# Turning the gathered token tiles of a last matrix stage: 128 x 128 on TensorE, or 32 x 32 on VectorE after a gather by column quarters

## The chip, the cores and the metric

One core of a Trainium2 chip runs the whole program. The metric is device time in microseconds (us) of one execution. PE is TensorE, DVE VectorE, ACT ScalarE, POOL GpSimd and SP SyncE. ACT, POOL and SP also issue DMAs.

## The reference

Three parts follow each other. Attention of 4 x 8 heads over 576 positions gives `x` with 2304 tokens of 512 numbers. A mixture of 8 experts sends each token through one expert. The last part, the one that is changed, is dense:

```python
def _moe2_ref(x, w1, w2, w3, w_out):            # x 2304 x 512, w1..w3 512 x 768, w_out 768 x 512
    h = np.maximum(np.maximum(x @ w1, x @ w2), x @ w3)
    return (h @ w_out).astype(np.float32)
```

Each row of `x` that enters it is the expert's row times the token's gate.

## The kernel before

The experts work on 25 tiles of 128 slots (`SLOT_TILES`), sorted by expert. PE makes the hidden rows of a tile (L1498), turns them (L1516) and makes its result (L1532). DVE copies the result to `y` (`y_out`, L1733), and SP stores it to `result_rows` in DRAM (`store`, L1281). While tiles 16 to 20 run, `inversion` (L1770) works out on DVE, with one set of products on PE, three tables for the tokens: the row of `result_rows` that a token has (`slot_row_of`), its gate (`gate_of`) and its row in the output (`out_row_of`). They count up the semaphore `tables_made`.

The last stage takes the 2304 tokens in 18 tiles of 128, in 6 blocks (`BLOCKS`) of 3 tiles (`JT`). Every engine runs a list of instructions written out by hand; semaphores tie them together. Within block b:

- POOL gathers the rows of a tile by an indirect DMA, one row of 512 numbers to each partition (`y_gather`, L1342), into `y_rows`, which has room for two blocks. `y_gather(0)` stands ahead of POOL's last weight work, `y_gather(1)` behind it, then comes one long subtraction for `w_out` (L1361), and then, for each block, `y_gather(b + 2)` and the three scatters of the output (`put_out`, L1350).
- ACT multiplies the rows by their gates (`scale`, L1420), between the third and the fourth of its six copies of the block before.
- PE turns a tile by four 128 x 128 transposes (`turn_y`, L1560). For blocks 1 to 5 it turns two tiles ahead of the output of the block before and one tile behind that output's first tile.
- DVE takes each turned tile from PSUM as a near part and a rest (`yT_out`, L1816 and L1818), so that a product is made of three passes of a reduced format.
- PE makes the hidden columns (`last_hidden`, L1577): 6 column groups f x 3 matrices x 4 chunks x 3 passes = 216 products of 384 columns. It starts when all three tiles of the block are in `yT` (semaphore `yT_done`).
- For each f, ACT copies the first of the three products to SBUF (`copies`, L1428; in block 0 DVE does it for the first three), and DVE takes the maximum with the second (L1830) and the third (L1833) and splits it in near part (L1837) and rest (L1839) of `u`. DVE's list is `maxima(b)`, then `yT_out(b + 1)`.
- PE makes the output (`last_output`, L1594): 3 tiles x 6 f x 3 passes = 54 products of 512 columns. It begins when f = 4 of `u` is done, and needs f = 5 after 15 products. ACT copies it from PSUM (`outputs`, L1435).

The order on PE is:

```python
for b in range(BLOCKS):
    last_hidden(b)
    if b + 1 < BLOCKS:
        turn_y(b + 1, range(2))
        last_output(b, range(1))
        turn_y(b + 1, range(2, JT))
        last_output(b, range(1, JT))
    else:
        last_output(b, range(JT))
```

Of the kernel before, what the change touches and what calls it, by code (L numbers as in the profile page):

```python
# [16 lines left out]
ALU = mybir.AluOpType  # L17
# [4 lines left out]
I32 = mybir.dt.int32  # L22
# [212 lines left out]
def lay_out(inputs):  # L235

    arrays = {name: np.ascontiguousarray(inputs[name]) for name in _INS}

    def by_dimension(a):
        return a.reshape(PAIRS, 2, HEADS, SEQ, DH).transpose(0, 2, 1, 4, 3)

    turned = by_dimension(arrays["q"])
    queries = np.zeros((PAIRS, HEADS, 2, DH, FULL * P + 2 * REM), np.float32)
    queries[..., :FULL * P] = turned[..., :FULL * P]
    for b in range(2):  # L250
        queries[:, :, b, :, FULL * P + b * REM:FULL * P + (b + 1) * REM] = turned[:, :, b, :, FULL * P:]
# [7 lines left out]
    arrays["v"] = np.ascontiguousarray(values).reshape(PAIRS, HEADS, HIDDEN, 2 * KEY_BLOCKS * DH)  # L259
    return arrays  # L260

# [792 lines left out]
def routing_constants():  # L1054
# [12 lines left out]
        "sign": row(1 - 2 * (e % 2)),  # L1067
        "out_row": out_rows() - ID_SHIFT,
    }
    at, n = {}, 0  # L1070
# [42 lines left out]
def build_moe(nc, sem, w, inputs, x_tok, x_tok_at, stage, stage_in, x_dram, x_stored, x_rows, slots, slots_at, near_done, w1_done, w2_done, far,  # L1113
# [8 lines left out]

    numbers_dram = nc.inline_tensor(np.broadcast_to(np.arange(P, dtype=np.float16)[None, :, None], (P, P, T)).copy(), name="numbers").ap()
    with ExitStack() as ctx:
        sb, over = area(nc, base), area(nc, base)
# [33 lines left out]
        compact = kept("compact", [P, TC], I32)  # L1159
        out_row_of, slot_row_of = (kept(name, [P, TC], I32) for name in ("out_row_of", "slot_row_of"))  # L1160
        gate_of = kept("gate_of", [P, TC])
        assert kept.end[0] <= inputs["const_at"] + 4 * inputs["at"]["ones"].stop
# [50 lines left out]
        LANES_C, WAYS_C = 5, 17  # L1213
        gathered = [sem(f"y_gathered{n}") for n in range(2)]
        scaled, y_turned, yT_near, yT_done = sem("y_scaled"), sem("y_turned"), sem("yT_near"), sem("yT_done")
        u_filled, u_copied, u_max2, u_max3 = sem("u_filled"), sem("u_copied"), sem("u_max2"), sem("u_max3")
# [8 lines left out]

        INVERT_AT = X_ROWS

        def c(name):
# [32 lines left out]

        def row_table(t):
            return slot_row_of[:, t:t + 1] if t < TC else route["row"][:, t:t + 1]

        def gate_table(t):
            return gate_of[:, t:t + 1] if t < TC else route["gate"][:, t:t + 1]

        def early_loads(sp, o_filled):
# [7 lines left out]
        def sync_part(sp):  # L1276
# [7 lines left out]

            with sp.Fori(0, PAIRS_OF_TILES) as it:
                for r in range(2):
                    store(2 * it + r, r)
            store(SLOT_TILES - 1, 0)
            sp.wait_ge(w1_done, HALF_LOADS * (E + 2))
# [12 lines left out]
        def gpsimd_part(pool):  # L1302
# [49 lines left out]

            pool.wait_ge(tables_made, 3)
            y_gather(0)
            for part in range(3):
                rests(E, part)
            y_gather(1)
            pool.wait_ge(wo_near, 1)
# [11 lines left out]
        def scalar_part(act):  # L1370
# [45 lines left out]
            def scale(b):  # L1416
                act.wait_ge(gathered[b % 2], 16 * JT * (b // 2 + 1))
                for j in range(JT):
                    t, n = b * JT + j, b % 2 * JT + j
                    nc.scalar.activation(y_rows[n], y_rows[n], ACT.Copy, scale=gate_table(t)).then_inc(scaled, 1)  # L1420

# [15 lines left out]
            nears(E, 0, half_group(E, 1))  # L1437
            act.wait_ge(tables_made, 3)
            scale(0)
# [3 lines left out]
            act.wait_ge(tiles_done, SLOT_TILES)  # L1443
            nc.scalar.copy(wo[:, 0], ring[:, 0:KF2, :]).then_inc(wo_near, 1)
            for b in range(BLOCKS):
                if b:
                    copies(b, range(0, KF2 // 2))
                if b + 1 < BLOCKS:
                    scale(b + 1)
                copies(b, range(KF2 // 2, KF2))  # L1450
                outputs(b)

        def tensor_part(pe):
# [89 lines left out]

            def y_bank(b, j):
                return yT_ps[j if b == 0 else j % 2]

            def turn_y(b, tiles):
                for j in tiles:
                    t = b * JT + j
                    pe.wait_ge(scaled, t + 1)  # L1550
                    if b == 0 and j < 2:
                        pe.wait_ge(x_T_done, SLOT_TILES - 1 + j)
                    elif b == 0:
                        pe.wait_ge(tables_made, 3)
                    elif j == 2:
                        pe.wait_ge(yT_done, b * JT + 1)
                    else:
                        pe.wait_ge(yT_done, b * JT)
                    for d in range(KD):
                        last = nc.tensor.transpose(y_bank(b, j)[:, d * P:(d + 1) * P], y_rows[b % 2 * JT + j][:, d * P:(d + 1) * P],  # L1560
                                                   ident[:])
                    last.then_inc(y_turned, 1)
# [43 lines left out]
            for t in range(1, SLOT_TILES):  # L1606
# [18 lines left out]

# [4 lines left out]
        def vector_part(dve):  # L1630
# [139 lines left out]
            def inversion(step):  # L1770
# [28 lines left out]
                else:  # L1799
                    way = lambda n: ways_ps[:, n * TC:(n + 1) * TC]  # L1800
                    dve.wait_ge(ways_summed, 1)
                    nc.vector.tensor_scalar(out_row_of[:], way(0), float(ID_SHIFT), None, ALU.add).then_inc(tables_made, 1)
                    nc.vector.tensor_scalar(slot_row_of[:], way(1), float(SLOT_SHIFT), None, ALU.add).then_inc(tables_made, 1)
# [4 lines left out]
                    nc.vector.scalar_tensor_tensor(gate_of[:], left[0][:], 1.0 / 4096, way(2), ALU.mult,  # L1808
                                                   ALU.add).then_inc(tables_made, 1)

            def yT_out(b):
                for j in range(JT):
                    near, rest = (yT[:, part, :, j * P:(j + 1) * P] for part in range(2))
                    turned_y = yT_ps[j if b == 0 else j % 2].rearrange("p (d i) -> p d i", i=P)
# [58 lines left out]
            for it in range(first_step, PAIRS_OF_TILES - 1):  # L1873
                for k in (1, 2):
                    x_out(it, k + 1)
                    relu(it, k)
                    if 2 * it + k in steps:
                        inversion(steps[2 * it + k])
                    y_out(it, k - 1)
                    h_out(it, k)  # L1880
# [119 lines left out]
```

## Time and profile before

| what | value |
|---|---|
| median of 3 runs | 942.52 us (940.28 to 944.61) |
| the profiled execution | 940.05 us, its span 938.3 us |
| PE busy | 883.4 us, 94% of the span |
| DVE, ACT, POOL busy | 57%, 36%, 35% |
| last stage, from the first L1577 to the end | 628.9 to about 935 us |

The span is what the profile shows from the first instruction to the last; the time of the run is a little longer. The chain of waits goes back from the last instruction to what released each step. The timeline lists an engine's instructions with their start, their duration and, in brackets, how long the engine had been idle and on whom it waited.

### The profile page before, as it was taken

What the parts mean: (1) busy time and instruction counts of PE and PEld (TensorE: products, weight loads), DVE (VectorE), ACT (ScalarE), POOL (GpSimd) and SP (SyncE); (2) the same over time, 40 slices, a digit from 0 to 9 for tenths busy, and PEclk for the clock granted to TensorE, in tenths of its full rate; (3) what the DMA queues carried; (4) which work ended last, traced back from release to release, by engine and by line L of the source; (5) the groups of instructions that cost most, each with busy time, mean ns of one, the idle gap of its engine ahead of it and who ended that gap; (6) DMA issues with size and microseconds to landing.
All of it is one profiled execution on the core that took longest, in us unless ns stands there. A gap on an engine that the chain in (4) does not pass through costs nothing.

```text
span 938.3 us, 24929 instructions
## 1 busy us (share of the span) xinstructions
PE 883.4 (94%) x9803; PEld 759.1 (81%) x9803; DVE 535.4 (57%) x1008; ACT 341.8 (36%) x750; POOL 329.4 (35%) x347
## 2 busy tenths in 40 slices
PE   6877899998998799999999999999999999999998
PEld 3456677777776588888888888889999999999997
DVE  7987889999995754444444764454424242323231
ACT  6975677787775233220002321242010101111000
POOL 0235545543431698540004662676210202010100
PEclk9978999999999899999999999999999999999999
DMA  4789688888775886530003551562110102000001
GB/s 156 268 237 250 182 202 228 219 228 227 183 179 188 286 270 208 168 112 24 23 23 101 160 189 48 161 194 104 57 45 12 57 1 68 1 34 1 34 1 34
DMA packets 70715, 121.13 MB, mean 129 GB/s; under 512 B 26648, under 2 KB 29992, under 8 KB 68600
## 3 DMA queue, kind: packets, MB, share of 16 engines
q1 hardware_dynamic: 46440, 74.04, 27.2%
q10 hardware_dynamic: 18784, 30.56, 10.9%
q0 software_dynamic: 5424, 15.58, 5.1%
q8 instruction: 49, 0.80, 0.4%
q14 instruction: 18, 0.15, 0.0%
HBM read 93.25 MB, written 26.90 MB: 128 GB/s over the span
## 4 chain that ended last, share of the span: by engine, by line
PE 73%; DVE 11%; issue 7%; POOL 3%; ACT 2%; DMA 1%; DVEq 1%; ACTq 0%; POOLq 0%
PE moe_banks L1577 24%; PE moe_banks L1498 14%; PE moe_banks L1532 13%; PE moe_banks L1594 8%; PE o_ps L679 5%; DVE hid L153 4%; DVE pT L791 3%; PE s_ps L643 3%; DVE probs L779 2%; PE moe_banks L1516 2%; POOL slots L1306 2%; PE moe_banks L1480 1%; DMA x_behind<-x_rows_by_tile,source 1%; ACT x_tok L874 1%; PE s_ps L635 1%
## 5 line engine op out<-in xcount | busy, mean ns | idle before, releaser
L1306 POOL TENSOR_TENSOR slots<-x_tok,slots 128x512 fp32r<-128x512 f32 (+1 forms) x116 | 140.8, 1253 | 152.7 <-ACT slots L1397 152.5
L1577 PE MATMUL moe_banks<-yT,slots 128*128 128x384 f32 x1080 | 193.1, 334 | 0.0
L1577 PEld LDWEIGHTS moe_banks<-yT,slots 128*128 128x128 f32 x1080 | 187.9, 188 | 0.5
L1397 ACT CAST slots<-x_tok 128x512 fp32r<-128x512 f32 (+1 forms) x116 | 67.7, 602 | 239.6 <-PE moe_banks L1498 124.2
L1498 PE MATMUL moe_banks<-slots,xT 128*128 x600 | 145.6, 399 | 0.6 <-issue 0.6
L1532 PE MATMUL moe_banks<-slots,hT 128*128 x600 | 140.4, 390 | 1.1 <-POOL slots L1306 0.6
L1532 PEld LDWEIGHTS moe_banks<-slots,hT 128*128 128x128 f32 x600 | 112.5, 188 | 25.0 <-issue 1.7
L1498 PEld LDWEIGHTS moe_banks<-slots,xT 128*128 128x128 f32 x600 | 112.4, 191 | 24.1 <-issue 1.0
L833 ACT ACTIVATE probs<-probs,negmax 128x576 f32<-128x576 f32 x144 | 111.1, 772 | 57.1 <-DVE negmax L779 55.9
L779 DVE CUSTOM_DVE_ANT_0 probs<-s_ps,bias 128x576 f32<-128x576 f32 x144 | 103.5, 752 | 23.0 <-PE s_ps L643 15.6
L679 PE MATMUL o_ps<-pT,v_raw 32*64 32x160 f32 (+1 forms) x4608 | 98.0, 295 | 13.2 <-issue 6.2
L791 DVE STREAM_TRANSPOSE pT<-probs 128x576 f32<-128x576 f32 x144 | 104.0, 757 | 0.0
L679 PEld LDWEIGHTS o_ps<-pT,v_raw 32*64 32x64 f32 x4608 | 79.1, 131 | 25.3 <-issue 23.7
L1830 DVE TENSOR_TENSOR best<-best,moe_banks 128x384 f32<-128x384 f32 x36 | 19.9, 554 | 132.0 <-PE moe_banks L1577 128.0
L1350 POOL DMA_INDIRECT out<-o,out_row_of x15 | 14.7, 982 | 198.7 <-ACT o L1435 198.7
L643 PE MATMUL s_ps<-kT,qT 64*128 64x288 f32 x720 | 65.8, 316 | 13.7 <-DVE negmax L779 12.1
L536 POOL TENSOR_TENSOR kT<-k_raw,kT 128x576 fp32r<-128x576 f32 x16 | 28.1, 1757 | 139.1 <-ACT kT L839 139.1
L1594 PE MATMUL moe_banks<-wo,u 128*128 128x512 f32 x324 | 76.5, 393 | 0.0
L643 PEld LDWEIGHTS s_ps<-kT,qT 64*128 64x128 f32 x720 | 51.5, 191 | 28.9 <-issue 14.6
L1428 ACT COPY best<-moe_banks 128x384 f32<-128x384 f32 x33 | 15.8, 479 | 152.8 <-PE moe_banks L1577 152.7
L1733 DVE COPY y<-moe_banks 128x512 f32<-128x512 f32 x25 | 17.3, 691 | 92.9 <-PE moe_banks L1532 92.9
L1594 PEld LDWEIGHTS moe_banks<-wo,u 128*128 128x128 f32 x324 | 60.1, 188 | 12.2
(186 smaller groups left out, 1015.6 us busy)
## 6 DMA issues: line engine op xcount, KB each, us to landing
x_tok<-in_moe_w ACTq DMA_DIRECT2D x96, 256.0 KB, 3.1
v_raw<-in_v SPq DMA_DIRECT2D x64, 288.0 KB, 5.5
bias_table<-staged SPq DMA_DIRECT2D x36, 296.0 KB, 3.1
bias<-bias_table SPq DMA_DIRECT2D x32, 288.0 KB, 5.5
result_rows<-y SPq DMA_DIRECT2D x25, 256.0 KB, 2.2
q_raw<-in_q SPq DMA_DIRECT2D x16, 320.0 KB, 3.8
k_raw<-in_k SPq DMA_DIRECT2D x16, 288.0 KB, 3.0
x_tok<-in_moe_w ACTq DMA_DIRECT2D x24, 192.0 KB, 2.5
```

The costliest lines, as they stand in the source:

```text
L153: last = nc.vector.tensor_scalar(hid[:, s % RING, q, 0:n], both[:, 0:n], scale[:, u:u + 1], nb1[:], ALU.mult, ALU.max)
L643: last = nc.tensor.matmul(s_ps[:, slot, half, 0:HALF], qT[u][a][lanes, s * P:(s + 1) * P], kT[u][c][lanes, keys], start=(n == 0), stop=ends)
L679: last = nc.tensor.matmul(o_ps[b * DH:(b + 1) * DH, a, columns], v_raw[u][lanes, b, c, :], pT[u][lanes, tiles, c * HIDDEN:(c + 1) * HIDDEN ...
L779: nc.vector.tensor_tensor_reduce(probs[:, step, b * SEQ:(b + 1) * SEQ].rearrange("p (a j) -> p a j", a=2), s_ps[:, slot, :, 0:HALF], bias[ ...
L791: nc.vector.transpose(pT[u][:, turned_tile(s, b), :], probs[:, step, b * SEQ:(b + 1) * SEQ]).then_inc(turned, 1)
L833: nc.scalar.activation(row, row, ACT.Exp, bias=negmax[:, 2 * step + b:2 * step + b + 1], scale=-1.0, accum_out=sums[:, u, tile:tile + 1]). ...
L1306: nc.gpsimd.tensor_tensor(rest, raw(n, rows), near.bitcast(F32), ALU.subtract).then_inc(part_done(e, part)[0], 1)
L1397: nc.scalar.copy(near, raw(n, rows)).then_inc(near_done, 1)
L1498: return nc.tensor.matmul(h_ps[:, side, :], xT[t % 2][:, a, d * P:(d + 1) * P], weights(parity, b, d * FF + side * BANK), start=first, sto ...
L1532: last = nc.tensor.matmul(y_ps, hT[:, a, f * P:(f + 1) * P], weights(parity, b, 2 * PER_W + f * MODEL), start=(f == 0 and n == 0), stop=(f ...
L1577: last = nc.tensor.matmul(u_ps[m], final_weight(far, slots, m, d, a, f), yT[:, c, d, :], start=(d == 0 and k == 0), stop=(d == KD - 1 and ...
L1594: last = nc.tensor.matmul(o_ps[j], u[:, c, f, j * P:(j + 1) * P], wo[:, a, f, :], start=(f == 0 and k == 0), stop=(f == KF2 - 1 and k == 2))
```

## The change

From block 1 on, a tile is gathered in four indirect DMAs instead of one. Gather g fetches, for the 32 tokens 32 g to 32 g + 31 of the tile, the four column quarters of each row; quarter a goes to partitions 32 a to 32 a + 31. DVE then turns the 128 x 512 tile in one instruction that turns each 32 x 32 square by itself, into PSUM; since the squares already lie in the right quadrant, this is the turned tile, with the 512 dimensions in another order. `w1`, `w2` and `w3` are put in that order on the host. PE has no transposes left for blocks 1 to 5. `yT_out` reads PSUM in runs of 32 numbers, in the order of the chunks.

The table for the gathers is per partition and gather, so the row numbers and gates go through DRAM: SP writes them out ahead of storing tile 20, reads them back by quarters ahead of storing tile 21, and DVE works out the row numbers (times 4, plus the quarter) at tile 22. Block 0 is still gathered by whole rows into the first half of `y_rows`; ACT scales it into the second half, with the columns in the new order, and PE turns it. `y_gather(1)` therefore waits until PE has turned block 0.

ACT scales a tile of blocks 1 to 5 in four pieces of 128 columns, each with its own gate column, and does all this behind the six copies of the block before (in block 0, behind the last three).

```diff
             sp.wait_ge(tables_made, ALL_MADE)
+            sp.dma_start(tables_dram, by_token[:].rearrange("p n t -> p (n t)")).then_inc(tables_sent, 16)
+            for t in range(TABLES_AT, SLOT_TILES):
+                if t == TABLES_AT + 1:
+                    sp.wait_ge(tables_sent, 16)
+                    for a in range(QUADRANTS):
+                        sp.dma_start(by_quarter[a * HIDDEN:(a + 1) * HIDDEN].rearrange("i g n t -> i g (n t)"),
+                                     tables_dram.rearrange("(g i) x -> i g x", i=HIDDEN)).then_inc(tables_back, 16)
+                store(t, t % 2)
...
-                    if b >= 2:
-                        pool.wait_ge(y_turned, t - 2 * JT + 1)
-                    nc.gpsimd.indirect_dma_start(y_rows[n], None, result_dram[0:(m + 1) * P, :],
-                                                 bass.IndirectOffsetOnAxis(ap=row_table(t), axis=0))\
-                        .then_inc(gathered[b % 2], 16)
+                    if b:
+                        pool.wait_ge(y_turned, JT if b == 1 else t - 2 * JT + 1)
...
+                    quarters = result_dram[0:(m + 1) * P, :].rearrange("s (a e) -> (s a) e", a=QUADRANTS)
+                    for g in range(QUADRANTS):
+                        nc.gpsimd.indirect_dma_start(y_rows[n][:, g * P:(g + 1) * P], None, quarters,
+                                                     bass.IndirectOffsetOnAxis(ap=rows_of[:, g, t:t + 1], axis=0))\
+                            .then_inc(gathered[b % 2], 16)
...
+                    for g in range(QUADRANTS):
+                        part = y_rows[n][:, g * P:(g + 1) * P]
+                        last = nc.scalar.activation(part, part, ACT.Copy, scale=by_quarter[:, g, 1, t:t + 1])
+                    last.then_inc(scaled, 1)
...
             for b in range(BLOCKS):
-                if b:
-                    copies(b, range(0, KF2 // 2))
+                copies(b, range(KF2 // 2 if b == 0 else 0, KF2))
                 if b + 1 < BLOCKS:
                     scale(b + 1)
-                copies(b, range(KF2 // 2, KF2))
                 outputs(b)
...
-            turn_y(0, range(JT))
+            turn_first_y()
             result(SLOT_TILES - 1, True)
             for b in range(BLOCKS):
                 last_hidden(b)
-                if b + 1 < BLOCKS:
-                    turn_y(b + 1, range(2))
-                    last_output(b, range(1))
-                    turn_y(b + 1, range(2, JT))
-                    last_output(b, range(1, JT))
-                else:
-                    last_output(b, range(JT))
+                last_output(b, range(JT))
...
             def yT_out(b):
...
+                        near, rest = (part.rearrange("p c (g i) -> p c g i", g=QUADRANTS) for part in (near, rest))
+                        turned_y = yT_ps[t % 2].rearrange("p (g c i) -> p c g i", g=QUADRANTS, c=KD)
+                        dve.wait_ge(scaled, t + 1)
+                        dve.wait_ge(yT_done, t - 1)
+                        nc.vector.transpose(yT_ps[t % 2], y_rows[b % 2 * JT + j]).then_inc(y_turned, 1)
                     dve.wait_ge(y_turned, b * JT + (j + 1))
```

Not shown: the order of the weights on the host, three more small instructions in the last step of `inversion` (`ALL_MADE` is 6 where it was 3), and the one of DVE at tile 22.

## Rows read from the trace of the kernel before

**Rows 1.** The page: busy time of PE, its share, its instructions.
```profile
PE 883.4 (94%) x9803; PEld 759.1 (81%) x9803; DVE 535.4 (57%) x1008; ACT 341.8 (36%) x750; POOL 329.4 (35%) x347
```

**Rows 2.** The chain of waits, blocks 1 and 5: start, duration, line, count.
```profile
680.18 37.47 PE moe_banks L1577 x216
717.64 0.87 PE moe_banks L1560 x8
718.52 4.11 PE moe_banks L1594 x18
722.63 0.44 PE moe_banks L1560 x4
723.07 8.21 PE moe_banks L1594 x36
...
922.07 12.30 PE moe_banks L1594 x54
```

**Rows 3.** Timeline of DVE around the end of block 1's hidden columns.
```profile
712.49 0.56 DVE L1839 TENSOR_TENSOR u<-best,u 128x384 fp32r<-128x384 f32 x1
...
717.75 0.56 DVE L1833 TENSOR_TENSOR best<-best,moe_banks 128x384 f32<-128x384 f32 x1 [1.53 <-PE moe_banks L1577]
...
718.74 0.56 DVE L1839 TENSOR_TENSOR u<-best,u 128x384 fp32r<-128x384 f32 x1
...
719.93 0.69 DVE L1818 TENSOR_TENSOR yT<-moe_banks,yT 128x512 fp32r<-128x512 f32 x1
720.54 0.68 DVE L1816 CAST yT<-moe_banks 128x512 fp32r<-128x512 f32 x1
```

**Rows 4.** Instructions of lines L791 and L1818: ns min/median/max, first and last start.
```profile
L791 DVE STREAM_TRANSPOSE pT<-probs x144: 733/772/776, 59.3 to 281.9; 128x576 f32<-128x576 f32 x144
...
L1818 DVE TENSOR_TENSOR yT<-moe_banks,yT x18: 690/691/692, 624.8 to 877.2; 128x512 fp32r<-128x512 f32 x18
```

**Rows 5.** Timeline of ACT in block 1, and the instructions of L1420.
```profile
695.17 1.95 ACT L1420 ACTIVATE x_tok<-x_tok,gate_of 128x512 f32<-128x512 f32 x3
...
713.52 0.48 ACT L1428 COPY best<-moe_banks 128x384 f32<-128x384 f32 x1 [5.76 <-PE moe_banks L1577]
...
L1420 ACT ACTIVATE x_tok<-x_tok,gate_of x15: 706/717/727, 619.5 to 798.6; 128x512 f32<-128x512 f32 x15
```

**Rows 6.** Timeline of POOL in block 0: gathers of block 1, then `w_out`.
```profile
640.02 0.96 POOL L1342 DMA_INDIRECT x_tok<-result_rows,slot_row_of  x1
641.29 0.95 POOL L1342 DMA_INDIRECT x_tok<-result_rows,slot_row_of  x1 [0.30 <-issue]
...
651.14 6.84 POOL L1361 TENSOR_TENSOR wo<-x_tok,wo 128x3072 fp32r<-128x3072 f32 x1 [7.66 <-ACT wo L1444]
```

**Rows 7.** Timeline of POOL, 19 gathers at the start of the experts.
```profile
309.64 1.37 POOL L1316 DMA_INDIRECT x_more<-x_rows_by_tile,source  x1 [0.31 <-issue]
...
329.56 0.94 POOL L1316 DMA_INDIRECT x_behind<-x_rows_by_tile,source  x1 [0.30 <-issue]
```

**Rows 8.** Timelines of DVE and PE in block 0, and the instructions of L1837.
```profile
654.75 3.45 DVE L1837 CAST u<-best 128x384 fp32r<-128x384 f32 x1
...
658.71 0.55 DVE L1830 TENSOR_TENSOR best<-best,moe_banks 128x384 f32<-128x384 f32 x1
...
660.13 5.36 PE L1577 MATMUL moe_banks<-yT,slots 128*128 128x384 f32 x30
...
L1837 DVE CAST u<-best x36: 359/359/3452, 636.0 to 922.8; 128x384 fp32r<-128x384 f32 x36
```

**Rows 9.** Landing of the DMAs of L1342, then of L1283.
```profile
DMA to landing us min/median/max: 3.3/3.6/6.9
...
DMA to landing us min/median/max: 2.0/2.2/5.7
```

**Rows 10.** Timeline of DVE at tiles 20 and 22.
```profile
572.04 0.69 DVE L1733 COPY y<-moe_banks 128x512 f32<-128x512 f32 x1 [3.57 <-PE moe_banks L1532]
...
596.51 0.69 DVE L1733 COPY y<-moe_banks 128x512 f32<-128x512 f32 x1 [4.22 <-PE moe_banks L1532]
```

More of the change, by code:

```diff
@@ L259, in lay_out @@
     arrays["v"] = np.ascontiguousarray(values).reshape(PAIRS, HEADS, HIDDEN, 2 * KEY_BLOCKS * DH)
+    for name in ("moe2_w1", "moe2_w2", "moe2_w3"):
+        weight = arrays[name]
+        arrays[name] = np.ascontiguousarray(weight.reshape(QUADRANTS, KD, HIDDEN, FF2).transpose(1, 0, 2, 3)).reshape(weight.shape)
     return arrays
@@ L1068, in routing_constants @@
         "out_row": out_rows() - ID_SHIFT,
+        "quarter": np.arange(P)[:, None] // HIDDEN,
     }
@@ L1123, in build_moe @@
     numbers_dram = nc.inline_tensor(np.broadcast_to(np.arange(P, dtype=np.float16)[None, :, None], (P, P, T)).copy(), name="numbers").ap()
+    tables_dram = nc.dram_tensor("rows_and_gates", [P, 2 * T], F32).ap()
     with ExitStack() as ctx:
@@ L1159, in build_moe @@
         compact = kept("compact", [P, TC], I32)
-        out_row_of, slot_row_of = (kept(name, [P, TC], I32) for name in ("out_row_of", "slot_row_of"))
-        gate_of = kept("gate_of", [P, TC])
+        out_row_of = kept("out_row_of", [P, TC], I32)
+        by_token = kept("by_token", [P, 2, T])
+        by_quarter = kept("by_quarter", [P, QUADRANTS, 2, T])
+        rows_of = by_quarter[:, :, 0, :].bitcast(I32)
+        first_rows = kept("first_rows", [P, JT], I32)
         assert kept.end[0] <= inputs["const_at"] + 4 * inputs["at"]["ones"].stop
@@ L1226, in build_moe @@
         INVERT_AT = X_ROWS
+        TABLES_AT, ALL_MADE, ROWS_AT = INVERT_AT + 4, 6, INVERT_AT + 6
+        assert TABLES_AT % 2 == 0
         def c(name):
@@ L1260, in results_until @@
             return min(b * JT + JT - 1 + E - 1 + JT, SLOT_TILES - 1) if b < BLOCKS - 1 else SLOT_TILES - 1
[L1262 to L1266, printed above, removed]
         def early_loads(sp, o_filled):
@@ L1283, in store @@
                 sp.dma_start(result_dram[bass.ds(t * P, P), :], y[r][:]).then_inc(stored[r], 16)
-            with sp.Fori(0, PAIRS_OF_TILES) as it:
+            with sp.Fori(0, TABLES_AT // 2) as it:
                 for r in range(2):
                     store(2 * it + r, r)
-            store(SLOT_TILES - 1, 0)
+            sp.wait_ge(tables_made, ALL_MADE)
+            sp.dma_start(tables_dram, by_token[:].rearrange("p n t -> p (n t)")).then_inc(tables_sent, 16)
[6 more added lines that the diff above has]
+                store(t, t % 2)
             sp.wait_ge(w1_done, HALF_LOADS * (E + 2))
@@ L1339, in y_gather @@
                     t, n = b * JT + j, b % 2 * JT + j
-                    if b >= 2:
-                        pool.wait_ge(y_turned, t - 2 * JT + 1)
-                    nc.gpsimd.indirect_dma_start(y_rows[n], None, result_dram[0:(m + 1) * P, :],
-                                                 bass.IndirectOffsetOnAxis(ap=row_table(t), axis=0))\
-                        .then_inc(gathered[b % 2], 16)
+                    if b:
+                        pool.wait_ge(y_turned, JT if b == 1 else t - 2 * JT + 1)
+                    if b == 0:
+                        nc.gpsimd.indirect_dma_start(y_rows[n], None, result_dram[0:(m + 1) * P, :],
+                                                     bass.IndirectOffsetOnAxis(ap=first_rows[:, t:t + 1], axis=0))\
+                            .then_inc(gathered[0], 16)
+                        continue
+                    quarters = result_dram[0:(m + 1) * P, :].rearrange("s (a e) -> (s a) e", a=QUADRANTS)
[3 more added lines that the diff above has]
+                            .then_inc(gathered[b % 2], 16)
             def put_out(b):
@@ L1351, in put_out @@
                                                  o[:, j, :], None).then_inc(out_stored[j], 16)
-            pool.wait_ge(tables_made, 3)
+            pool.wait_ge(tables_made, ALL_MADE)
             y_gather(0)
@@ L1356, in gpsimd_part @@
                 rests(E, part)
+            pool.wait_ge(rows_made, 1)
             y_gather(1)
@@ L1416, in scale @@
             def scale(b):
-                act.wait_ge(gathered[b % 2], 16 * JT * (b // 2 + 1))
+                act.wait_ge(gathered[b % 2], 16 * JT * (QUADRANTS * (b // 2 + b % 2) + (b % 2 == 0)))
                 for j in range(JT):
                     t, n = b * JT + j, b % 2 * JT + j
-                    nc.scalar.activation(y_rows[n], y_rows[n], ACT.Copy, scale=gate_table(t)).then_inc(scaled, 1)
+                    if b == 0:
+                        nc.scalar.activation(y_rows[JT + j].rearrange("p (c a i) -> p a c i", a=QUADRANTS, c=KD),
+                                             y_rows[n].rearrange("p (a c i) -> p a c i", a=QUADRANTS, c=KD),
+                                             ACT.Copy, scale=by_token[:, 1, t:t + 1]).then_inc(scaled, 1)
+                        continue
+                    for g in range(QUADRANTS):
+                        part = y_rows[n][:, g * P:(g + 1) * P]
+                        last = nc.scalar.activation(part, part, ACT.Copy, scale=by_quarter[:, g, 1, t:t + 1])
+                    last.then_inc(scaled, 1)
             def copies(b, part):
@@ L1437, in scalar_part @@
             nears(E, 0, half_group(E, 1))
-            act.wait_ge(tables_made, 3)
+            act.wait_ge(tables_made, ALL_MADE)
             scale(0)
@@ L1542, in invert, with turn_first_y @@
                 last.then_inc(ways_summed, 1)
[L1544 to L1551, printed above, removed]
+            def turn_first_y():
+                for j in range(JT):
+                    pe.wait_ge(scaled, j + 1)
+                    if j < 2:
                         pe.wait_ge(x_T_done, SLOT_TILES - 1 + j)
[L1553 to L1556, printed above, removed]
                     else:
-                        pe.wait_ge(yT_done, b * JT)
+                        pe.wait_ge(tables_made, ALL_MADE)
                     for d in range(KD):
-                        last = nc.tensor.transpose(y_bank(b, j)[:, d * P:(d + 1) * P], y_rows[b % 2 * JT + j][:, d * P:(d + 1) * P],
-                                                   ident[:])
+                        last = nc.tensor.transpose(yT_ps[j][:, d * P:(d + 1) * P], y_rows[JT + j][:, d * P:(d + 1) * P], ident[:])
                     last.then_inc(y_turned, 1)
@@ L1802, in inversion @@
                     nc.vector.tensor_scalar(out_row_of[:], way(0), float(ID_SHIFT), None, ALU.add).then_inc(tables_made, 1)
-                    nc.vector.tensor_scalar(slot_row_of[:], way(1), float(SLOT_SHIFT), None, ALU.add).then_inc(tables_made, 1)
+                    nc.vector.tensor_scalar(first_rows[:], way(1)[:, 0:JT], float(SLOT_SHIFT), None, ALU.add).then_inc(tables_made, 1)
+                    nc.vector.tensor_scalar(by_token[:, 0, 0:TC], way(1), float(SLOT_SHIFT), None, ALU.add).then_inc(tables_made, 1)
+                    nc.vector.tensor_scalar(by_token[:, 0, TC:], route["row"][:, TC:], 0.0, None, ALU.add).then_inc(tables_made, 1)
+                    nc.vector.tensor_copy(by_token[:, 1, TC:], route["gate"][:, TC:]).then_inc(tables_made, 1)
                     nc.vector.tensor_scalar(left[1][:], way(4), 1.0 / 4096, None, ALU.mult).then_inc(inverted, 1)
@@ L1807, in inversion, with rows_by_quarter @@
                     dve.wait_ge(inverted, WAYS_C + 2)
-                    nc.vector.scalar_tensor_tensor(gate_of[:], left[0][:], 1.0 / 4096, way(2), ALU.mult,
+                    nc.vector.scalar_tensor_tensor(by_token[:, 1, 0:TC], left[0][:], 1.0 / 4096, way(2), ALU.mult,
                                                    ALU.add).then_inc(tables_made, 1)
+            def rows_by_quarter():
+                dve.wait_ge(tables_back, 16 * QUADRANTS)
+                nc.vector.scalar_tensor_tensor(rows_of, by_quarter[:, :, 0, :], float(QUADRANTS),
+                                               c("quarter").unsqueeze(1).broadcast_to([P, QUADRANTS, T]), ALU.mult,
+                                               ALU.add).then_inc(rows_made, 1)
             def yT_out(b):
                 for j in range(JT):
+                    t = b * JT + j
                     near, rest = (yT[:, part, :, j * P:(j + 1) * P] for part in range(2))
-                    turned_y = yT_ps[j if b == 0 else j % 2].rearrange("p (d i) -> p d i", i=P)
+                    if b == 0:
+                        turned_y = yT_ps[j].rearrange("p (d i) -> p d i", i=P)
+                    else:
+                        near, rest = (part.rearrange("p c (g i) -> p c g i", g=QUADRANTS) for part in (near, rest))
[3 more added lines that the diff above has]
+                        nc.vector.transpose(yT_ps[t % 2], y_rows[b % 2 * JT + j]).then_inc(y_turned, 1)
                     dve.wait_ge(y_turned, b * JT + (j + 1))
@@ L1878, in vector_part @@
                         inversion(steps[2 * it + k])
+                    if 2 * it + k == ROWS_AT:
+                        rows_by_quarter()
                     y_out(it, k - 1)
```

2 lines of the change are left out of this document (added).

## The prediction

> **What bounds the kernel now.** I read the page first: PE is busy for 94% of the span, no other engine for 60% [rows 1]. The chain of waits says what that means for the last stage: from block 0's first hidden column to the last output it is PE's own instructions back to back, with no other engine between them [rows 2]. So in this stage the end moves by what PE has to do, unless a new wait comes in. The reader should see the two L1560 rows in block 1: 0.87 + 0.44 = 1.31 us in which PE turns the next block's tiles. Block 5, which has nothing to turn, goes straight from its hidden columns into 54 output products in 12.30 us, where block 1 needs 4.11 + 8.21 = 12.32 us [rows 2].
>
> Then I read the timelines of DVE, ACT and POOL around two places: an ordinary block boundary, and block 0, where POOL still has work to do. Below, T is the end of a block's hidden columns on PE; in block 1 it is 717.64 us [rows 2].
>
> **The change part by part.**
>
> *PE.* Sixty transposes go, 12 in each of 5 boundaries: 5 x 1.31 = 6.55 us. By the other reckoning, block 1's period is 37.47 + 0.87 + 4.11 + 0.44 + 8.21 = 51.10 us and block 5's, without turning, 37.47 + 12.30 = 49.77 us: 1.33 us each, 6.65 in all [rows 2]. I take 6.6 us. Block 0's own 12 transposes stay.
>
> *Does PE find its next operand without the filler?* The 8 transposes gave DVE 0.87 us before the output. The output begins when f = 4 of `u` is done: 712.49 + 0.56 = 713.05, 4.6 us before T [rows 3]. It needs f = 5 after 15 products of 12.30/54 = 0.228 us, at T + 3.4; DVE has it at 718.74 + 0.56 = 719.30 = T + 1.7 [rows 2, 3]. 1.7 us to spare: nothing. Without that cover each boundary would pay what is missing.
>
> *DVE takes the turning.* Behind `maxima(b)` it now runs, for each of three tiles, a 32 x 32 turn of 128 x 512, a cast and a subtraction. For the turn the nearest row is L791, 0.77 us for 576 columns from SBUF to SBUF; below it stands 512/576 of its shortest, 0.65 us, above it 0.78 [rows 4]. I take 0.77, since the output in PSUM is not seen. Cast and subtraction take 0.68 and 0.69 us now; a cast begins 0.61 us after a subtraction did, and for the cast, whose end the subtraction has to see, I count 0.72 [rows 3, 4]. The new order in PSUM, runs of 32, is not seen either; below, the same 0.69; above, I let it double. So DVE is done at T + 1.7 + 3 x (0.77 + 0.72 + 0.61) = T + 8.0, or with doubling at T + 1.7 + 3 x (0.77 + 2 x 1.38) = T + 12.3. PE asks for `yT` when the output ends, at T + 12.3. Hidden by the output on both bounds, with 4.3 us to spare on the value I take; 15 turns of 0.77 = 11.6 us of DVE work would lie open without it. Behind DVE's new waits for `scaled` stands only `maxima(b + 1)`, which can't begin before PE's next block.
>
> *ACT.* The scaling moves behind the copy of f = 5, which ends at 713.52 + 0.48 = 714.0, T - 3.6 [rows 5]. Three whole tiles take 1.95 us. Twelve pieces take from 1.95 us (cost by columns) to 12 x 0.72 = 8.6 us (each piece as long as a whole tile); between them, the 128 x 384 copy at 0.48 puts a quarter nearer to 0.3 than to 0.72, so some 4 us: the first tile at T - 2.3, the last at T + 0.4. DVE wants them at T + 1.7, T + 3.8 and T + 5.9; at the upper bound they come at T - 0.7, T + 2.2 and T + 5.0. Hidden either way. Behind it on ACT waits `outputs(b)`, whose first tile is ready at T + 4.1 and which nobody needs before the next block. In block 0 the copy of f = 3 no longer stands behind a scaling.
>
> *POOL and its queue.* Twelve indirect DMAs a block instead of three. They were issued every 1.25 us, 0.95 busy and 0.30 of issue; in a run of 19 at the start of the experts the pace holds to the last, with one at 1.37 + 0.31 = 1.68 us [rows 6, 7]. A gather still has 128 rows, one to a partition, now of 512 bytes. Value taken 1.25, bounds 1.25 and 1.68: 15 to 20 us a block, inside a block of about 50. They land 3.6 us after their issue, 6.9 at worst [rows 9], while the rows are scaled a block later. `put_out(0)`, which stands behind `y_gather(2)`, comes later; the tiles that it stores are overwritten only a block later.
>
> *Block 0* is where POOL's order counts. `y_gather(1)` begins at 640.02; 12 x 1.25 us put its end, and the start of the `w_out` subtraction (now 651.14), at 655.1, so that it ends at 655.1 + 6.84 = 662.0, before the output at block 0's T = 717.64 - 51.10 = 666.5. At 1.68 us it would be 660.3 and 667.2. But a DVE instruction stands in its way: while that subtraction runs, the cast of f = 3 takes 3.45 us instead of 0.36, and comes free as POOL ends at 657.98 [rows 6, 8]. Now the cast at 654.75 gets through, and the subtraction behind it, due at 655.15, meets POOL's. If it is held to 662.0, it ends at 662.6, the maximum with the second product of f = 4 at 663.1, and PE, which wants that for f = 5 at 660.13 + 2.08 = 662.2, waits 0.9 us. If it gets in first, nothing. At 1.68 us a gather the cast of f = 4 is held to 667.2 instead, `u` is done at 668.1, and the output begins 1.6 us late. So 0 to 1.6 us; I take 0.5.
>
> The Trainium skill, "SBUF — State Buffer", section "Who interferes with whom", says that the port pair which VectorE shares with GpSimd is locked for a whole instruction, and that a VectorE instruction with two SBUF inputs contends with a GpSimd one that reads SBUF. The 3.45 us agree for a cast; for a subtraction held that long no run here shows it. By the page block 0 would pay the whole 0.9 and the sum would be 5.7.
>
> *The tables, scale(0), SP.* SP's write follows the storing of tile 19 (copied to 572.7), its four reads that of tile 20 (halfway to 596.51, about 585) [rows 10]. SP's stores land in 2.2 us, 5.7 at worst [rows 9], so the tables are back by 592 or so, when DVE asks for them at tile 22; its next work there comes at 596.51 after an idle 4.22 us, and at tile 20 the three more small instructions stand before 3.57 us of idle time [rows 10]. Nothing, and at worst a few tenths of a microsecond. `scale(0)` keeps three instructions of 128 x 512 in another order; I cost it at nothing, and if it took twice as long, that would be 1.95 us more once [rows 5], ahead of POOL's weights for block 0.
>
> **Sum.** 6.6 - 0.5 = 6.1 us off the profiled execution: 940.05 - 6.1 = 933.95, a ratio of 0.9935. The profiled run lies 2.5 us below the median shown; on the median, 942.52 x 0.9935 = 936.4 us.
>
> **Rivals.**
>
> *VectorE's turning lies open (slower).* All of it runs between T + 1.7 and the end of the output at T + 12.3, so it decides once cast and subtraction in the new order take over 1.38 us each, twice today's. At three times, 2.07 us, DVE ends at 1.7 + 3 x (0.77 + 4.14) = T + 16.4: 4.1 us open in 5 boundaries, 20.5 - 6.1, some 14 us slower: 957. It speaks for it that no row shows reads of PSUM in such runs; against it that L791 and the casts cost by the column. 6%.
>
> The Trainium skill, "VectorE: DVE Perf Modes", section "Rules for kernel authors", gives a 128 x 128 transpose to TensorE where PSUM is a fit destination. The rows agree on the price, 0.44 us a tile on PE and about 0.77 on DVE, and by the page, if the turning were what the end waits for, the change would cost 15 x 0.33 = 5 us.
>
> *The gathers hold up `w_out`.* Quarters may cost POOL more than whole rows. From 1.64 us each the subtraction ends after T of block 0; at 2.0 it ends at 671.0, PE waits about 4.5 us once, and 2 us of the gain remain: 940.4. At 2.2 the gain is gone. Against it: the pace of 19 in a row. 8%.
>
> *The freed time turns into a wait at the same place.* The transposes covered 1.31 us of every boundary; if the splitting of f = 5 comes out 3 us later than the rows have it, PE waits as long as it turned, and the time stays at 942.5. For it: DVE and PE meet there; against it: block 5 has no transposes and its 54 products show no gap. 10%.
>
> **How the numbers follow.** My forecast has the other 76%. I count 0.5%, 4.7 us, as about what a measurement of this kernel can tell from no change. A gain of 6.1 with single runs spread over 4.3 us falls below that in some 10 of the 76. Faster 0.66; same 0.10 + 0.10 + 0.06 = 0.26; slower 0.06 + 0.02 = 0.08. The likeliest case alone spans a gain of 5.0 to 6.65 us, 935.9 to 937.5, with 2 us of spread 934 to 939.5. The range reaches from 932.5 to 941, taking in the gathers' case and most of the third.
>
> **What would show it.** L1560 with 12 instructions left, all in block 0; block periods of 49.8 us, with PE free of waits at every boundary; L791's neighbour on DVE at 0.7 to 0.8 us and the last subtraction at about T + 8; scaled tiles ahead of T + 1.7; gathers still 1.25 us apart; in block 0 the `w_out` subtraction at about 655 to 662 and a DVE instruction held beside it. A wait of PE for `yT` at the block starts, or a gather pace over 1.64 us, would make it wrong.

## The result, and the profile after

The changed kernel takes 937.13 us (median of 15 runs, 935.68 to 940.59), the kernel before 943.59 us in the same session (15 runs). The ratio is 0.9941, with a 95% interval of 0.9927 to 0.9954: 5.6 us faster, between 4.3 and 6.9. Forecast were 6.1 us and a ratio of 0.9935. The profiled execution of the changed kernel took 936.44 us, its span is 934.6 us.

The chain of waits in the last stage of the changed kernel (start, duration, line, count; L1596 is what was L1577, L1613 what was L1594):

```profile
631.39 25.00 PE moe_banks L1596 x144
...
656.48 0.56 DVE best L1864
...
657.07 7.10 DVE u L1868
...
664.66 0.56 DVE best L1861
...
665.27 4.43 PE moe_banks L1596 x24
669.70 12.28 PE moe_banks L1613 x54
681.98 37.46 PE moe_banks L1596 x216
719.45 12.28 PE moe_banks L1613 x54
731.73 37.46 PE moe_banks L1596 x216
...
918.43 12.30 PE moe_banks L1613 x54
```

From block 1 on the chain is PE alone, as in [rows 2], and the two L1560 rows of each block are gone: the period is 731.73 - 681.98 = 49.75 us instead of 51.10. In block 0 something new stands in it: after 144 of its 216 hidden products the chain goes over DVE, with 7.10 us in one cast, before it comes back to PE. Block 0's hidden columns end at 669.70, 38.31 us after they began, instead of 37.47.

The stage as a whole takes 918.43 + 12.30 - 631.39 = 299.34 us. The chain of the kernel before has block 0 begin with this row, and it ends with the last one of [rows 2], so the stage took 922.07 + 12.30 - 629.07 = 305.30 us:

```profile
629.07 37.47 PE moe_banks L1577 x216
```

So 5.96 us went. In the parts it is 5 x (51.10 - 49.75) = 6.75, less 0.84 in block 0, which makes 5.91; the rest is rounding of the periods.

The timeline of DVE at the end of block 1 (T = 719.45):

```profile
720.54 0.56 DVE L1870 TENSOR_TENSOR u<-best,u 128x384 fp32r<-128x384 f32 x1
721.01 0.72 DVE L1845 STREAM_TRANSPOSE moe_banks<-x_tok 128x512 f32<-128x512 f32 x1
721.77 0.69 DVE L1847 CAST yT<-moe_banks 128x512 fp32r<-128x512 f32 x1
...
726.66 0.69 DVE L1849 TENSOR_TENSOR yT<-moe_banks,yT 128x512 fp32r<-128x512 f32 x1
```

The splitting of f = 5 ends at T + 1.65, the three tiles are done at 727.35 = T + 7.9, and PE asks for them at 731.73 = T + 12.3. The turn takes 0.72 us, and the cast that reads PSUM in runs of 32 takes 0.69, hardly more than the 0.68 of [rows 3].

ACT and POOL beside it:

```profile
715.32 0.48 ACT L1457 COPY best<-moe_banks 128x384 f32<-128x384 f32 x1 [5.76 <-PE moe_banks L1596]
715.70 3.62 ACT L1448 ACTIVATE x_tok<-x_tok,by_quarter 128x128 f32<-128x128 f32 x12
```

```profile
642.37 0.96 POOL L1362 DMA_INDIRECT x_tok<-result_rows,by_quarter  x1
...
656.12 0.94 POOL L1362 DMA_INDIRECT x_tok<-result_rows,by_quarter  x1 [0.30 <-issue]
657.08 6.84 POOL L1382 TENSOR_TENSOR wo<-x_tok,wo 128x3072 fp32r<-128x3072 f32 x1
```

Twelve pieces of scaling take 3.62 us and are done at T - 0.1. Twelve gathers of quarters are issued every 1.25 us, as whole rows were [rows 6, 7], and land in 2.5 us by the median of their issues:

```profile
DMA to landing us min/median/max: 2.4/2.5/3.6
```

That puts the subtraction for `w_out` at 657.08 to 663.92, and here is what it does to DVE and PE (two timelines, block 0):

```profile
657.07 7.09 DVE L1868 CAST u<-best 128x384 fp32r<-128x384 f32 x1
664.19 0.56 DVE L1870 TENSOR_TENSOR u<-best,u 128x384 fp32r<-128x384 f32 x1
664.66 0.55 DVE L1861 TENSOR_TENSOR best<-best,moe_banks 128x384 f32<-128x384 f32 x1
```

```profile
665.27 3.39 PE L1596 MATMUL moe_banks<-yT,slots 128*128 128x384 f32 x18 [0.57 <-DVE best L1861]
```

The cast of f = 3 and POOL's subtraction begin within 0.01 us of each other, and the cast comes free when POOL is done. The maximum of f = 4 (664.66), which PE needs for the second product of f = 5, comes late, and PE stands idle for 0.57 us.

### The profile page after: what moved, and what is told of

Its sections match the earlier page's. It is cut to its first block, busy times and chain, and to the rows that moved or that the text cites. A ratio compares the mean times of both kernels' runs of the same rounds, so it can differ in the third digit from the quotient of the medians.

```text
span 934.6 us, 24908 instructions
## 1 busy us (share of the span) xinstructions
PE 877.1 (94%) x9743; PEld 752.1 (80%) x9743; DVE 551.2 (59%) x1027; ACT 349.8 (37%) x795; POOL 372.4 (40%) x392
## 4 chain that ended last, share of the span: by engine, by line
PE 69%; DVE 13%; issue 7%; POOL 4%; DMA 3%; ACT 3%; DVEq 1%; ACTq 1%; POOLq 0%
PE moe_banks L1596 23%; PE moe_banks L1560 13%; PE moe_banks L1526 13%; PE moe_banks L1613 8%; PE o_ps L682 4%; DVE hid L153 4%; DVE pT L794 4%; PE s_ps L646 3%; POOL slots L1319 3%; DVE probs L782 2%; PE moe_banks L1544 2%; PE moe_banks L1508 1%; DMA x_behind<-x_rows_by_tile,source 1%; DMA x_rows_by_tile<-x_tok 1%; ACT x_tok L877 1%
## 5 line engine op out<-in xcount | busy, mean ns | idle before, releaser
L1596 PE MATMUL moe_banks<-yT,slots 128*128 128x384 f32 x1080 | 193.4, 334 | 0.6 <-DVE best L1861 0.6
L1596 PEld LDWEIGHTS moe_banks<-yT,slots 128*128 128x128 f32 x1080 | 187.9, 188 | 1.4 <-DVE best L1861 0.9
L1560 PE MATMUL moe_banks<-slots,hT 128*128 x600 | 140.4, 390 | 1.0 <-POOL slots L1319 0.6
L1560 PEld LDWEIGHTS moe_banks<-slots,hT 128*128 128x128 f32 x600 | 112.5, 188 | 25.0 <-issue 1.7
L1613 PE MATMUL moe_banks<-wo,u 128*128 128x512 f32 x324 | 74.7, 390 | 0.0
L1613 PEld LDWEIGHTS moe_banks<-wo,u 128*128 128x128 f32 x324 | 60.7, 188 | 12.4
```

The source lines that it names most:

```text
L1560: last = nc.tensor.matmul(y_ps, hT[:, a, f * P:(f + 1) * P], weights(parity, b, 2 * PER_W + f * MODEL), start=(f == 0 and n == 0), stop=(f ...
L1596: last = nc.tensor.matmul(u_ps[m], final_weight(far, slots, m, d, a, f), yT[:, c, d, :], start=(d == 0 and k == 0), stop=(d == KD - 1 and ...
L1613: last = nc.tensor.matmul(o_ps[j], u[:, c, f, j * P:(j + 1) * P], wo[:, a, f, :], start=(f == 0 and k == 0), stop=(f == KF2 - 1 and k == 2))
```

## The experiments

Each is compared with runs of the kernel before on the same chip. The ratio of the change itself is 0.994.

**1. One transpose of four (kernel before).** What are PE's transposes worth by themselves? Three of the four transposes of each tile of blocks 1 to 5 are left out.

```diff
-                    for d in range(KD):
+                    for d in range(KD if b == 0 else 1):
                         last = nc.tensor.transpose(y_bank(b, j)[:, d * P:(d + 1) * P], ...
```

> The kernel before, with one of the four transposes for each tile of blocks 1 to 5 left on TensorE; the other three quarters of these tiles are not turned. My theory: the time is TensorE's list alone, so 45 of the 60 transposes at 0.109 us go, 4.9 us, ratio to before 0.995, and the block period falls from 51.1 to 50.1 us. Rival: the transposes cover VectorE's splitting of u or the taking of yT, and PE waits where it used to turn; then the period stays at 51.1 us and the ratio at 1.000.

Ratio 0.9953 (0.9939 to 0.9967). Block 1 in its chain of waits:

```profile
683.50 37.47 PE moe_banks L1577 x216
720.97 0.22 PE moe_banks L1560 x2
721.18 4.13 PE moe_banks L1594 x18
725.32 0.11 PE moe_banks L1560
725.42 8.21 PE moe_banks L1594 x36
```

The period is 50.13 us, 0.97 less than before, and what is left of the turning is 0.33 of 1.31 us. No wait takes its place: what PE no longer has to do is the time that goes.

**2. VectorE turns twice, three times, five times (changed kernel).** How far does the output hide it? The edit shown is that for twice; for three and five times, `range(1)` and `1 * (t - JT)` have 2 and 4 in place of 1.

```diff
+        again = sem("turned_again")
...
+                        for n in range(1):
+                            nc.vector.transpose(yT_ps[t % 2], y_rows[b % 2 * JT + j]).then_inc(again, 1)
+                            dve.wait_ge(again, 1 * (t - JT) + n + 1)
                         nc.vector.transpose(yT_ps[t % 2], y_rows[b % 2 * JT + j]).then_inc(y_turned, 1)
```

> The changed kernel, with VectorE turning each tile of blocks 1 to 5 twice, 0.72 us more a tile. My theory: VectorE is done at T + 10.3 us instead of T + 7.9 and PE asks at T + 12.3, so the time is that of the change, ratio to before 0.994. Rival: VectorE's turning already sets the start of a block; then each of five boundaries pays 2.3 us, 11 us in all, ratio 1.006.

Ratio 0.9927 (0.9902 to 0.9952), and block periods of 49.75 us: 15 more turns cost nothing.

> The changed kernel, with VectorE turning each tile of blocks 1 to 5 three times. My theory: VectorE is done at T + 7.9 + 6 x 0.76 = T + 12.5, 0.2 us after PE asks, and PE then waits about 0.3 us at each of five boundaries with TensorE's clock left at 1.00: some 2 us more than the change. Rival: any wait of PE at a boundary brings the clock down as the five turns did; then each block also loses 1.5 to 3 us of its 37.5.

One run, 938.89 us, which by timing alone can't be told from the change. PE at the start of block 2, and the windows of its hidden columns (us, busy time and instructions of PE, PEld, DVE, ACT, POOL, granted clock, DMA share, GB/s):

```profile
732.42 5.47 PE L1597 MATMUL moe_banks<-yT,slots 128*128 128x384 f32 x30 [0.25 <-DVE yT L1853]
```

```profile
734.00:771.00 37.00, 37.00 (x214) 36.83 (x213) 11.41 (x23) 6.39 (x18) 11.41 (x13) 1.00 0.10 29
```

PE begins to wait, 0.25 us, where it was forecast, and the granted clock stays at 1.00. The block period is 732.42 - 682.15 = 50.27 us, 0.52 more than the change's, so a block loses 0.27 us beyond the wait; its 216 products take 37.7 us in the chain of waits instead of 37.5. Why is not shown.

> The changed kernel, with VectorE turning each tile of blocks 1 to 5 five times. My theory: VectorE is done at T + 7.9 + 12 x 0.78 = T + 17.3 us, 5.0 us after PE asks, at five boundaries: block periods of 54.8 us and 25 us in all, some 962 us. Rival: the 4.4 us that the trace shows as free on VectorE are not free, because ScalarE's output copies and GpSimd's gathers meet it there; then the loss is over 35 us.

One run, 973.45 us, a span of 971.7. The same place:

```profile
744.07 0.69 DVE L1853 TENSOR_TENSOR yT<-moe_banks,yT 128x512 fp32r<-128x512 f32 x1
```

```profile
744.82 5.43 PE L1597 MATMUL moe_banks<-yT,slots 128*128 128x384 f32 x17 [4.81 <-DVE yT L1853]
```

```profile
742.00:744.00 2.00, 0.00 (x0) 0.00 (x0) 1.93 (x3) 0.00 (x0) 1.52 (x2) 0.71 0.38 143
745.00:749.00 4.00, 4.00 (x13) 4.00 (x14) 0.00 (x0) 0.00 (x0) 3.09 (x4) 0.50 0.25 60
751.00:787.00 36.00, 36.00 (x206) 35.57 (x205) 12.74 (x25) 5.91 (x17) 5.07 (x5) 1.00 0.04 12
```

PE's wait is 4.81 us, near the 5.0 of the theory, and VectorE itself is not slower. Five such waits make 24 us, but the run is 36.3 us longer than the change. The rows show why: the granted clock falls while PE stands idle, PE begins the block at 0.50 of 2.4 GHz, the lower of the clock's two levels, and the row from 751 on shows 1.00 again. The 216 products take 39.1 to 40.4 us in the chain of waits instead of 37.5, 11.1 us over five blocks. Neither theory had that; the rival's sum came out, its reason did not.

**3. The scaling between the copies (changed kernel).** Does its place matter?

```diff
-                copies(b, range(KF2 // 2 if b == 0 else 0, KF2))
+                if b:
+                    copies(b, range(0, KF2 // 2))
                 if b + 1 < BLOCKS:
                     scale(b + 1)
+                copies(b, range(KF2 // 2, KF2))
```

> The changed kernel, with ScalarE's scaling put back between the third and the fourth copy of a block. My theory: in blocks 1 to 4 nothing changes, periods of 49.75 us, since ScalarE is idle 5.8 us between copies and the twelve pieces take 3.6. In block 0 the scaling waits for the last gather to land, at about 659.6 us, and the copy of f = 3 stands behind it: it comes at 663.2 instead of 652.6, PE waits 7 to 8 us in f = 4, and the whole is about as slow as before, ratio 1.000 to 1.002. Rival: the place of the scaling is of no importance, as the scaled tiles are early either way; then the ratio is that of the change, 0.994.

Ratio 1.0021 (1.0008 to 1.0034). ACT, then PE, in block 0:

```profile
662.60 3.61 ACT L1448 ACTIVATE x_tok<-x_tok,by_quarter 128x128 f32<-128x128 f32 x12 [6.13 <-DMA x_tok<-result_rows,by_quarter]
666.24 0.48 ACT L1457 COPY best<-moe_banks 128x384 f32<-128x384 f32 x1
```

```profile
666.77 7.02 PE L1598 MATMUL moe_banks<-yT,slots 128*128 128x384 f32 x30 [6.46 <-ACT best L1457]
```

Block 0 alone pays, since its twelve gathers land late and the copy stands behind the scaling that waits for them; from block 1 on the period is 49.75 us. The ratio is 0.008 above that of the change, 7.5 us: without the move of the scaling the whole gain would have gone into one wait.

**4. What holds PE in block 0 (changed kernel).** First the subtraction in six pieces.

```diff
-            nc.gpsimd.tensor_tensor(wo[:, 1], ring[:, 0:KF2, :], wo[:, 0].bitcast(F32), ALU.subtract).then_inc(wo_done, 1)
+            for f in range(KF2):
+                nc.gpsimd.tensor_tensor(wo[:, 1, f], ring[:, f, :], wo[:, 0, f].bitcast(F32), ALU.subtract).then_inc(wo_done, 1)
...
-                        pe.wait_ge(wo_done, 1)
+                        pe.wait_ge(wo_done, KF2)
```

> The changed kernel, with GpSimd's one subtraction of 128x3072 for w_out cut into six of 128x512, at the same place. My theory: block 0 loses 0.84 us because the cast of f = 3 on VectorE is held for 7.09 us, to the end of that one instruction. With pieces of about 1.2 us VectorE is held for no more than a piece at a time, about 1.2 us each for the cast and the subtraction, PE does not wait, and block 0's hidden columns take 37.5 us instead of 38.3; the run gets 0.8 us shorter, which is at the edge of what timing shows. Rival: the wait comes from something else in block 0 (ScalarE's copies standing behind the copy of w_out, or the twelve gathers on GpSimd's queue); then the hidden columns of block 0 still take 38.3 us.

Ratio 0.9947 (0.9927 to 0.9967), no better. DVE and POOL:

```profile
660.31 7.83 DVE L1869 CAST u<-best 128x384 fp32r<-128x384 f32 x1
```

```profile
660.38 7.53 POOL L1383 TENSOR_TENSOR wo<-x_tok,wo 128x512 fp32r<-128x512 f32 x6
```

My theory fell: the cast is held through all six instructions, and block 0's hidden columns take 39.05 us in the chain of waits, 0.74 more than in the change. The same pieces with a wait on the semaphore of the one before (`pool.wait_ge(wo_done, f)` ahead of each):

> The changed kernel, with the subtraction for w_out in six pieces, each of which waits for the end of the one before by a semaphore. In six pieces without waits the cast of f = 3 was held for 7.83 us, through all of them. Theory A: GpSimd keeps the port as long as its next instruction is already waiting at its engine; with a semaphore between them it lets go, the cast and the subtraction are held for one piece each, about 0.4 to 1.3 us, and block 0's hidden columns take 37.5 us. Theory B: VectorE gets the port only when GpSimd has no arithmetic left; then the cast is held for 7 to 8 us again and the hidden columns take 38.3.

Ratio 0.9926 (0.9912 to 0.9940). DVE, POOL and, in the chain of waits, block 0:

```profile
658.05 1.54 DVE L1870 CAST u<-best 128x384 fp32r<-128x384 f32 x1
659.63 1.52 DVE L1872 TENSOR_TENSOR u<-best,u 128x384 fp32r<-128x384 f32 x1
```

```profile
658.07 8.33 POOL L1384 TENSOR_TENSOR wo<-x_tok,wo 128x512 fp32r<-128x512 f32 x6
```

```profile
632.37 37.46 PE moe_banks L1598 x216
```

Cast and subtraction get in between, each held for about one piece (8.33 / 6 = 1.4 us), and PE does not wait, though POOL works 1.5 us longer than in the change. So it is POOL's arithmetic that holds DVE, and a gap at POOL decides when DVE gets in. That the next instruction already waiting at POOL is what keeps the port, theory A's wording, is argued from these two runs and not shown by itself.

The other way is to let the subtraction start earlier, ahead of the last four gathers:

```diff
-            def y_gather(b):
+            def y_gather(b, tiles=range(JT)):
...
-            y_gather(1)
+            y_gather(1, range(2))
             pool.wait_ge(wo_near, 1)
...
+            y_gather(1, range(2, JT))
             for b in range(BLOCKS):
```

> The changed kernel, with the subtraction for w_out on GpSimd moved ahead of the last four gathers of block 1, so that it runs at about 652.6 to 659.5 us instead of 657.1 to 663.9. My theory: the cast of f = 3 is held to 659.5 only, and the maximum of f = 4 is done before PE asks for it at 664.7; block 0's hidden columns take 37.5 us, and the last scaled tile is still there 3 us before VectorE wants it: 0.8 us shorter than the change. Rival: the later gathers make the scaled tiles late, and PE waits for yT at the start of block 1; then block 1 begins later and the gain is gone or turned round.

Ratio 0.9918 (0.9904 to 0.9933).

```profile
657.46 2.53 DVE L1869 CAST u<-best 128x384 fp32r<-128x384 f32 x1
```

```profile
631.78 37.46 PE moe_banks L1597 x216
669.24 12.28 PE moe_banks L1614 x54
```

The cast is held to 660.0 only, and PE's wait is gone; block 1 begins when the output ends, at 681.5, so the rival's late tiles did not come. This version was run once more beside the change itself:

> The kernel with the subtraction for w_out ahead of the last four gathers, once more and beside the change itself. My theory: 0.8 us shorter than the change by its trace, 7.4 us shorter than the kernel before, ratio 0.992. Rival: the earlier 0.9918 was the luck of those runs, and it stands at the change's 0.994.

> The changed kernel itself, once more. My theory: the first hidden column of the last stage begins somewhere between 629 and 636 us in every kernel of this study, with no relation to the change, and what the change gives is read from there to the end: 299.9 us. Rival: the change makes the stages ahead of it some 2 us longer; then its last stage begins at 631.4 or later again.

0.9921 (0.9907 to 0.9934) against 0.9930 (0.9916 to 0.9945) for the change. By the traces this version is 0.84 us faster than the change and 6.8 us faster than the kernel before in its last stage (the 7.4 expected above was too much); the timings lean the same way, but their intervals overlap, and timing alone does not tell the two apart.

**5. Does the change cost anything ahead of the last stage?** In the timelines of PE the changed kernel's stage began at 631.2 us, in the repeat at 634.1, the kernel before's at 628.9. The repeat does not part the two theories on it, as both allow for 634.1. So the kernel before was run again.

> The kernel before, once more, for one profile. In the traces so far the last stage begins at 628.9 and 632.8 us in the two kernels with the old tables, and from 631.2 to 635.3 us in those with the new ones. My theory: the start wanders from run to run and the change does not move it; then this one begins between 629 and 636, as likely above 631 as below. Rival: the new tables cost the stages ahead some 2 us; then it begins at about 629 again. From the first hidden column to the last output it takes 305.3 us either way.

It began at 630.5, and the stage took 305.3 us. With the old tables the starts are 628.9, 630.5 and 632.8, with the new ones 631.0 to 635.2 over ten traces. They overlap, and the means are about 2 us apart: the starts alone don't settle it, with only three of the old kind. The times of the runs say more. From the start of the stage to the end of the run it is 940.05 - 628.9 = 311.1 us and 941.70 - 630.5 = 311.2 in the two traces of the kernel before, and 936.44 - 631.2 = 305.2 and 939.32 - 634.1 = 305.2 in the two of the change. So an estimate for the medians of 943.59 and 937.13 us, if the rest of a run is as long as in these traces, has the stage begin at about 632.4 in the kernel before and 631.9 in the changed one: no sign of a cost ahead of it, and 628.9 was an early start. A loss of 2 us would also leave 4 us, a ratio of 0.9958, which lies outside the intervals of the change in both of its measurements and of the two turns; only the interval of the six pieces, 0.9927 to 0.9967, takes it in.

## Why the prediction was right, point by point

**PE's transposes.** 6.6 us were forecast; 6.75 went. Experiment 1 shows the same for a part: three quarters of the transposes left out, 0.97 of 1.31 us saved in a block.

**The next operand without the filler.** Forecast T + 1.7 for f = 5, measured T + 1.65. The third rival, a wait in the place of the turning, did not come: no block from 1 on has one.

**DVE's turning.** Forecast 0.77 us a turn and T + 8.0 in all, measured 0.72 and T + 7.9; the upper bound for reading PSUM in runs of 32 was far too high. Twice and three times the turning bracket the margin where the forecast has it, at 4.3 us. The Trainium skill, "VectorE: DVE Perf Modes", section "Rules for kernel authors", gives a 128 x 128 transpose to TensorE. TensorE is quicker at it here too, 0.44 us a tile against 0.72, but its time was the scarce one.

**ACT.** Forecast some 4 us, measured 3.62, at no cost. That the copies no longer stand behind the scaling was mentioned in half a sentence and is worth some 7.5 us in block 0: without it the ratio is 1.002. That the gain depends on it stood in no term of the sum.

**POOL.** Forecast 1.25 us a gather, measured 1.25; the second rival fell.

**Block 0.** Forecast 0 to 1.6 us, 0.5 taken; measured 0.84. The path was right: a DVE instruction held to the end of POOL's subtraction makes the maximum late that PE wants. The instruction was not: I had the cast getting through, 0.35 us ahead of POOL, and the subtraction held, and it was the cast. That is not a matter of the 0.01 us by which the two met in the first trace. In all five traces that have the subtraction whole and in this place, the cast began 0.00 to 0.60 us ahead of it and was held to its end each time. The widest is that of the five turns, DVE and POOL:

```profile
658.27 7.68 DVE L1872 CAST u<-best 128x384 fp32r<-128x384 f32 x1
```

```profile
658.87 6.85 POOL L1383 TENSOR_TENSOR wo<-x_tok,wo 128x3072 fp32r<-128x3072 f32 x1
```

A cast of 0.36 us [rows 8] would have been over 0.24 us before POOL's subtraction began, as far as the profile's starts on POOL, which are rough, can be trusted. Why it did not get through stays open.

The Trainium skill, "SBUF — State Buffer", section "Who interferes with whom", has one side of the port pair blocked "for the whole instruction" of the other; with that the prediction came to 0.9, nearer than the 0.5 taken. The subtraction, with two SBUF inputs, is held as well, as the page says, for 1.52 us instead of 0.56 in experiment 4. But "for the whole instruction" was not enough there: six instructions on end held DVE for 7.83 us.

**Tables.** Nothing forecast, and nothing found: the last of them is made at 594.55, before 4.08 us of idle time on DVE, and by the estimate of experiment 5 the stage begins no later.

```profile
594.55 0.22 DVE L1830 SCALAR_TENSOR_TENSOR by_quarter<-by_quarter,const 128x72 int32<-128x72 f32 x1
598.85 0.69 DVE L1746 COPY y<-moe_banks 128x512 f32<-128x512 f32 x1 [4.08 <-PE moe_banks L1560]
```

**The sum.** 6.1 forecast, 5.96 in the trace, 5.6 (4.3 to 6.9) in time. The transposes gave 0.15 more than forecast and block 0 took 0.34 more; the two misses are small and partly cancel.

## What to carry to other kernels

Where one engine's list is the whole chain, an operation may move to a slower engine at a profit, if it fits behind work that is there anyway; count that margin in microseconds and find its end by doubling the moved work. Then follow what the move displaces on the other queues: here the only new waits were in the first block, where twelve gathers pushed a long GpSimd instruction onto VectorE's path, and where a copy queued behind the gathers would have cost the whole gain. A long GpSimd instruction is placed by what VectorE does beside it; cutting it helped here only with a wait between the pieces.

## What the runs showed of the hardware that was not expected

Six GpSimd subtractions issued on end held a VectorE cast for 7.83 us, as one long one did for 7.09; with a semaphore wait between them it was 1.54 us.

A VectorE cast that began up to 0.60 us ahead of a long GpSimd subtraction, and takes 0.36 us alone, was held to the subtraction's end.

A wait of PE cost more than its length in these traces. In block 0 of the change 0.57 us of idle time go with 0.84 us lost, and in the three turns 0.25 us with 0.52 us a block, at a granted clock of 1.00; what the other 0.27 us are is not shown. After waits of 4.81 us in the five turns PE began at 0.50 of the full clock, and the blocks lost another 1.6 to 2.9 us. In experiment 3, after 6.46 us, the 5 us from 666 on show 0.58 of the full 2.4 GHz, near the lower of the clock's two levels, 1.2 GHz:

```profile
666.00:671.00 5.00, 4.23 (x15) 4.23 (x16) 2.02 (x4) 0.99 (x3) 4.23 (x4) 0.58 0.08 26
```
